# Chunked recurrent attention before two networks: the carried state in three groups of heads instead of four pairs

**Profiler page.** How to read it: one execution, slowest core, us unless ns; L and a number is a source line. 1 busy time by engine, 2 the same in 40 slices (tenths; PEclk the granted TensorE clock), 3 DMA queues, 4 the chain that set the end, 5 groups by cost and what they waited for, 6 DMA issues and landing times.

```text
span 863.8 us, 15379 instructions
## 1 busy us (share of the span) xinstructions
PE 848.7 (98%) x5698; PEld 835.5 (97%) x5698; DVE 635.7 (74%) x1175; ACT 475.9 (55%) x1041; POOL 300.4 (35%) x302
## 2 busy tenths in 40 slices
PE   8799999999999999999999989999999999999997
PEld 8799999999999999999999989999999999999997
DVE  6579767766677677766664468888888888888885
ACT  5345443433433533434335677777777777777775
POOL 4664542222222212322102673333333333333333
PEclk9879999999999999999999999999999999999999
DMA  7292822322323333225003440301010101010000
GB/s 247 72 303 68 267 86 85 130 84 86 130 85 122 127 128 130 91 86 197 1 1 110 134 140 1 115 1 61 9 70 1 65 6 61 10 54 16 6 19 24
DMA packets 30839, 74.07 MB, mean 86 GB/s; under 512 B 3120, under 2 KB 16944, under 8 KB 30768
## 3 DMA queue, kind: packets, MB, share of 16 engines
q1 hardware_dynamic: 30720, 73.07, 24.7%
q10 hardware_dynamic: 48, 0.05, 0.0%
HBM read 61.11 MB, written 11.99 MB: 85 GB/s over the span
## 4 chain that ended last, share of the span: by engine, by line
PE 60%; issue 23%; POOL 13%; ACT 1%; DVE 1%; DMA 1%; POOLq 0%; SPq 0%; ACTq 0%
PE h L555 23%; POOL g_lo L1246 13%; PE acc L565 7%; PE acc L567 7%; PE acc L566 7%; PE x L532 4%; PE s L480 3%; PE x L539 2%; PE x L519 2%; PE s L507 2%; PE s L555 1%; PE acc L635 1%; DMA kvo_s<-kvo 1%; POOLq L1244 0%; PE acc L532 0%
## 5 line engine op out<-in xcount | busy, mean ns | idle before, releaser
L555 PE MATMUL h<-xT,w_in 128*128 128x384 f32 x1536 | 306.7, 342 | 1.3 <-DVE xT L984 1.3
L555 PEld LDWEIGHTS h<-xT,w_in 128*128 128x128 f32 x1536 | 270.4, 191 | 1.6 <-DVE xT L984 1.6
L681 ACT ACTIVATE t_f<-h 128x384 f32<-128x384 f32 x192 | 94.2, 491 | 303.9 <-PE h L555 303.9
L565 PE MATMUL acc<-w_out,g_hi 128*128 128x320 f32 x768 | 243.8, 317 | 4.6 <-POOL g_lo L1246 4.6
L567 PE MATMUL acc<-w_out,g_lo 128*128 128x320 f32 x768 | 237.6, 309 | 0.0
L566 PE MATMUL acc<-w_out,g_hi 128*128 128x320 f32 x768 | 236.5, 308 | 0.0
L1246 POOL TENSOR_TENSOR g_lo<-g_f,g_hi 128x384 fp32r<-128x384 f32 x128 | 131.8, 1029 | 213.5 <-ACT g_hi L681 213.5
L565 PEld LDWEIGHTS acc<-w_out,g_hi 128*128 128x128 f32 x768 | 144.5, 188 | 7.3 <-POOL g_lo L1246 3.1
L999 DVE TENSOR_TENSOR g_f<-h,t_f 128x384 f32<-128x384 f32 x128 | 71.1, 556 | 103.7 <-ACT t_f L681 101.0
L566 PEld LDWEIGHTS acc<-w_out,g_hi 128*128 128x128 f32 x768 | 144.6, 188 | 0.0
L567 PEld LDWEIGHTS acc<-w_out,g_lo 128*128 128x128 f32 x768 | 144.2, 188 | 0.0
(11 more groups left out here) (132 smaller groups left out, 859.0 us busy)
## 6 DMA issues: line engine op xcount, KB each, us to landing
qk_s<-qk SPq DMA_DIRECT2D x24, 512.0 KB, 3.6
kvo_s<-kvo SPq DMA_DIRECT2D x24, 484.0 KB, 4.4
D<-g_dram SPq DMA_DIRECT2D x21, 512.0 KB, 5.5
x_dram<-stage SPq DMA_DIRECT2D x8, 960.0 KB, 7.2
xT<-x_dram SPq DMA_DIRECT2D x8, 960.0 KB, 4.8
eG_b<-e_dram SPq DMA_DIRECT2D x46, 128.0 KB, 5.8
out<-x SPq DMA_DIRECT2D x24, 160.0 KB, 1.8
raw_in<-w1i SPq DMA_DIRECT2D x8, 384.0 KB, 4.5
```

What stands on the lines that cost most here:

```text
L555: last = nc.tensor.matmul(bank[:, 0:BLOCK], w(a), x[:, k, :], start=(n == 0), stop=(n == 7))
L565: nc.tensor.matmul(acc[t][:, 0:DM], g_hi[:, s, r], w_out[:, 0, j, :], start=(j == 0), stop=False)
L681: copy = lambda o, i, **k: nc.scalar.activation(o, i, ACT.Copy, **k)
```

**Starting point.**

| | us |
|---|---|
| median of 3 runs (860.95 to 861.41) | 861.32 |
| profiled execution, its own time | 865.5 |
| span of its trace | 863.8 |
| TensorE busy in the span | 848.7 (98%) |
| VectorE, ScalarE, GpSimd busy | 635.7, 475.9, 300.4 |
| TensorE busy from 120 to 220 us of the trace | 100.00 |
| products of the state `L507`, to `s`, x144 records | 18.3 |
| products `L519`, to `x`, x152 records | 19.9 |

**Computes.**

```python
for t in range(S):            # B, H, S, D = 4, 8, 768, 40
    m_new = maximum(f[t] + m, i[t])
    f_stab, i_stab = exp(f[t] + m - m_new), exp(i[t] - m_new);  m = m_new
    C = f_stab * C + i_stab * outer(v[t], k[t])
    n = f_stab * n + i_stab * k[t]
    y[t] = sigmoid(o[t]) * (C @ q[t]) / maximum(abs(n @ q[t]), 1)
x = y.transpose(0, 2, 1, 3).reshape(3072, 320)
h = x @ w_in;   x = maximum(0.01 * h, h) @ w_out      # w_in 320 x 2048
h = x @ w2_in;  out = (h * cos(h)) @ w2_out
```

**Modification.** The state is held for groups of three heads (3, 3 and 2), one head each 40 rows, as full products in `C`, other heads' blocks included. A masked copy `Cm`, in two buffers, is written by GpSimd and read by the carried products. The queries are loaded a second time, stacked for three heads, from a new input `q3` straight into `qe`, where GpSimd scales them in place; the scales `eG_b` come by three transfers in place of two. A step of the state or of the carried part takes three products in place of four. The update on VectorE is three fused instructions in place of one product and two sums. The scores wait for the new `F_done` (the state updated), the carried products for `C_done` (the state masked).

```diff
-        UNIT_DMAS, DECAY_DMAS = 2, 3
+        UNIT_DMAS, DECAY_DMAS = 3, 4
@@ load_unit_inputs
                 sp.dma_start(qk_s[:, p, :, :, :].rearrange("p a g t -> p (a g t)"),
                              qk[bass.ds(b, 1), c].rearrange("a p n -> (a p) n")).then_inc(done, 16)
+                sp.dma_start(qe[0:PACK * HD, p, :, :].rearrange("p g t -> p (g t)"),
+                             q3[bass.ds(b, 1), c].rearrange("a p n -> (a p) n")).then_inc(done, 16)
                 sp.dma_start(kvo_s[:, p, :], kvo[bass.ds(b, 1), c].rearrange("a p n -> (a p) n")).then_inc(done, 16)
@@ load_unit_scales
-                for e in range(2):
-                    x = e_dram[c, bass.ds(b, 1), PAIRS * e:PAIRS * (e + 1)].rearrange("a h t -> a (h t)")
-                    sp.dma_start(eG_b[64 * e:64 * e + 64, p, :, :].rearrange("p h t -> p (h t)"),
-                                 x.to_broadcast([64, PAIRS * CHUNK])).then_inc(done, 16)
+                for i in range(PACK):
+                    x = e_dram[c, bass.ds(b, 1), i::PACK]
+                    n = len(range(i, HEADS, PACK))
+                    sp.dma_start(eG_b[HD * i:HD * (i + 1), p, 0:n, :], x.to_broadcast([HD, n, CHUNK])).then_inc(done, 16)
@@ unit_scores
-                    pe.wait_ge(C_done, b * (CHUNKS - 1) + c)
+                    pe.wait_ge(F_done, b * (CHUNKS - 1) + c)
@@ unit_state
-                    for g in range(PAIRS):
-                        last = nc.tensor.matmul(score_banks(b, c)[0][:, g * 2 * VD:(g + 1) * 2 * VD],
-                                                kw[:, c % 2, g, :, :].rearrange("p e n -> p (e n)"),
-                                                v_s[:, c % BUFS, g::PAIRS, :], start=True, stop=True)
+                    for g in range(GROUPS):
+                        n, r = group_rows(g), group_cols(g)
+                        last = nc.tensor.matmul(score_banks(b, c)[0][0:n, r],
+                                                kw[:, c % 2, g * PACK * HD:g * PACK * HD + n],
+                                                v_s[:, c % BUFS, PACK * g:min(PACK * (g + 1), HEADS), :].rearrange("p h d -> p (h d)"),
+                                                start=True, stop=True)
@@ unit_carried
-                    for g in range(PAIRS):
-                        nc.tensor.matmul(output_heads(b, c)[:, g::PAIRS, :], qe[0:64 + HD, c % 2, g, :],
-                                         C[0:64 + HD, (c - 1) % 2, g, :, :],
+                    for g in range(GROUPS):
+                        n, r = group_rows(g), group_cols(g)
+                        nc.tensor.matmul(output_bank(b, c)[:, r], qe[0:n, c % BUFS, g, :], Cm[0:n, (c - 1) % 2, r],
                                          start=(g == 0), stop=False, skip_group_check=True)
@@ state (VectorE)
-                    tt(every(new), every(old), eG_b[0:64 + HD, c % BUFS, :, CHUNK - 1:CHUNK].to_broadcast([64 + HD, PAIRS, 2 * VD]),
-                       ALU.mult).then_inc(C_step, 1)
-                    dve.wait_ge(C_step, b * (CHUNKS - 2) + c)
-                    for e in range(2):
-                        last = tt(new[r[e], :, e, :], u[r[e], :, e, :], new[r[e], :, e, :], ALU.add)
-                last.then_inc(C_done, 1)
+                    for g in range(GROUPS):
+                        n, r = group_rows(g), group_cols(g)
+                        last = nc.vector.scalar_tensor_tensor(C[0:n, r], C[0:n, r], eG_b[0:n, c % BUFS, g, CHUNK - 1:CHUNK],
+                                                              u[0:n, r], ALU.mult, ALU.add)
+                last.then_inc(F_done, 1)
@@ GpSimd
-            nc.gpsimd.memset(C[:, :, :, :], 0.0)
-            nc.gpsimd.memset(kw[:, :, :, :, :], 0.0).then_inc(consts, 1)
+            own_heads()      # writes the mask `own`, 128 x 3 x 41, with a memset and two selects
             def carried(c):
-                nc.gpsimd.tensor_tensor(qe[:, c % 2, :, :], q_s[:, c % BUFS, :, :], eG_b[:, c % BUFS, :, :], ALU.mult).then_inc(qe_done, 1)
+                p = c % BUFS
+                for n, g in ((PACK * HD, slice(0, GROUPS - 1)), (group_rows(GROUPS - 1), slice(GROUPS - 1, GROUPS))):
+                    last = nc.gpsimd.tensor_tensor(qe[0:n, p, g, :], qe[0:n, p, g, :], eG_b[0:n, p, g, :], ALU.mult)
+                last.then_inc(qe_done, 1)
 
             def keys(c):
-                dst = kw[:, c % 2, :, :, 0:HD].rearrange("p g e d -> p e g d")
-                k = kn_s[:, c % BUFS, :, :].rearrange("p (e g) d -> p e g d", e=2)
-                f = colb[:, 1, c, :].rearrange("p (e g) -> p e g", e=2)
-                for e in range(2):
-                    last = nc.gpsimd.tensor_tensor(dst[:, e], k[:, e], f[:, e].unsqueeze(2).to_broadcast([P, PAIRS, HD]), ALU.mult)
-                last.then_inc(kw_done, 1)
+                nc.gpsimd.tensor_tensor(kw[:, c % 2, :].rearrange("p (h d) -> p h d", h=HEADS), kn_s[:, c % BUFS, :, :],
+                                        colb[:, 1, c, :].unsqueeze(2).to_broadcast([P, HEADS, HD]), ALU.mult).then_inc(kw_done, 1)
 
+            def own_state(b, c):
+                pool.wait_ge(F_done, b * (CHUNKS - 1) + c + 1)
+                pool.wait_ge(own_step, 3)
+                rows, r = state_parts()[0]
+                heads = lambda x: x.rearrange("p (g n) -> p g n", n=PACK * VD)
+                mask = own[:, :, :].rearrange("p i d -> p (i d)")
+                nc.gpsimd.tensor_tensor(heads(Cm[rows, c % 2, r]), heads(C[rows, r]),
+                                        mask[rows, :].unsqueeze(1).to_broadcast([PACK * HD, GROUPS - 1, PACK * VD]), ALU.mult)
+                rows, r = state_parts()[1]
+                nc.gpsimd.tensor_tensor(Cm[rows, c % 2, r], C[rows, r], mask[rows, 0:r.stop - r.start], ALU.mult).then_inc(C_done, 1)
@@ unit_weights, after the scaling and the mask of unit c
+                if c > 0:
+                    own_state(b, c - 1)
@@ GpSimd, opening
             first_keys(1)
+            own_state(0, 0)
             first_mask(2)
             pool.wait_ge(O_done, 1)
             first_scaled(2)
             second_rates()
             first_keys(2)
+            own_state(0, 1)
             split_in_lo(0)
```

More of the change, by code:

```diff
@@ L37 @@
 PAIRS = HEADS // 2
+PACK, GROUPS = 3, 3
 VD = HD + 1
@@ L71, with build @@
 PROD_FREE = 4
-def build(nc, qk, kvo, ig, fg, w1i, w1o, w2i, w2o, out, g_dram, e_dram, x2_dram):
+def build(nc, qk, q3, kvo, ig, fg, w1i, w1o, w2i, w2o, out, g_dram, e_dram, x2_dram):
     ctx = ExitStack()
@@ L103, in build @@
         D = sb("D", [P, BUFS, HEADS, CHUNK])
-        eG_b = sb("eG_b", [P, BUFS, PAIRS, CHUNK])
+        eG_b = sb("eG_b", [P, BUFS, GROUPS, CHUNK])
         kvo_s = sb("kvo_s", [P, BUFS, KVO])
-        qe = sb("qe", [P, 2, PAIRS, CHUNK])
-        kw = sb("kw", [P, 2, PAIRS, 2, 64])
-        C = sb("C", [P, 2, PAIRS, 2, VD])
+        qe = sb("qe", [P, BUFS, GROUPS, CHUNK])
+        kw = sb("kw", [P, 2, DM])
+        C = sb("C", [P, GROUPS * PACK * VD])
+        Cm = sb("Cm", [P, 2, GROUPS * PACK * VD])
+        own = sb("own", [P, PACK, VD])
         nrm = sb("nrm", [P, 2, HEADS])
@@ L165, in build @@
         O_done = sem("O_done")
-        C_step = sem("C_step")
+        F_done = sem("F_done")
+        own_step = sem("own_step")
         C_done = sem("C_done")
@@ L221, in late, with group_rows, group_cols @@
             return unit(b, c) - TILES + 1
+        def group_rows(g):
+            return min(PACK, HEADS - PACK * g) * HD
+        def group_cols(g):
+            return slice(PACK * VD * g, VD * min(PACK * (g + 1), HEADS))
         def half_cols(k):
@@ L456, in first, with state_parts @@
             return isinstance(b, int) and b == 0 and c < TILES
+        def state_parts():
+            whole = slice(0, group_cols(GROUPS - 2).stop)
+            return ((slice(0, PACK * HD), whole), (slice(0, group_rows(GROUPS - 1)), group_cols(GROUPS - 1)))
         def score_banks(b, c):
@@ L704, in first_state @@
                 act.wait_ge(U_done, 1)
-                act.wait_ge(consts, 4)
-                u = score_banks(0, 0)[0][:, 0:HEADS * VD].rearrange("p (g e d) -> p g e d", g=PAIRS, e=2)
-                for e in range(2):
-                    r = slice(64 * e, 64 * e + HD)
-                    last = copy(C[r, 0, :, e, :], u[r, :, e, :])
-                last.then_inc(C_done, 1)
+                for rows, r in state_parts():
+                    last = copy(C[rows, r], score_banks(0, 0)[0][rows, r])
+                last.then_inc(F_done, 1)
             def column_copy(k, half):
@@ L962, in state @@
                     dve.wait_ge(decays_in[c], decays_loaded(b, c))
-                u = score_banks(b, c)[0][:, 0:HEADS * VD].rearrange("p (g e d) -> p g e d", g=PAIRS, e=2)
-                r = [slice(0, HD), slice(64, 64 + HD)]
-                old, new = C[:, (c - 1) % 2, :, :, :], C[:, c % 2, :, :, :]
+                u = score_banks(b, c)[0]
+                if not first(b, c):
+                    dve.wait_ge(C_done, b * (CHUNKS - 1) + c)
```

(30 more changed lines are left out.)

**Forecast.** TensorE was taken to bound the kernel where the change acts; 861.3 us less 4.5 us for shorter state steps plus 0.8 us for the larger first load gave 857.6 us, range 854.0 to 861.5.

**Outcome.** New time over old: 0.9906, so faster.

The changed kernel takes 853.6 us (853.08 to 854.47) against 861.37 us before; the ratio is 0.9906 with a 95% interval of 0.9883 to 0.9928.

The account below looks back on a forecast made before the run.

Parts of the forecast that it names:

- TensorE alone sets this stretch: From 60 us on, through the first network, TensorE is full and waits for nobody between two steps.
- The 35 steps forecast: Full stretch: some 35 steps (17 updates, 18 carried products) get shorter, giving 3.9 to 4.9 us.
- a step would take 0.71 to 0.74 us: State products on TensorE: three of 123, 123 and 82 columns, 0.11 to 0.14 us less than the 0.85 us before.
- The opening, charged with 0.8 us: First unit's load grows by 180 KB ahead of the values the first scores wait for, adding 0.8 us.
- The masking on GpSimd, charged with nothing: Masking delays the opening's carried product about 1 us, but VectorE is later; GpSimd has room in the main stretch: no charge.
- three fused instructions on VectorE, forecast to cancel: State update: three fused instructions in place of one product and two sums roughly cancel in time.
- The way to be slower: Extra query loads at 41 to 60 us make weights late, TensorE idles at lower clock: near 865 us; slower given 0.11.

**Why the prediction was right in direction and wrong in size.**

The measured cause: the first network with the units between its products, where TensorE never waits, became 7.7 us shorter (382.4 to 374.65 us between two fixed instructions), because the fp32 products of the state take 0.57 us (increment) and 0.62 us (carried part) a unit in place of 0.85 us each. The rest of the kernel came out even, as far as its opening, which varies by 3 us from one execution to the next, lets one see. The times went from 861.37 to 853.6 us.

- **That TensorE alone sets this stretch, so that a step is worth what its instructions take:** right. The kernel before with one product in four left out, 0.213 us for each of 33 steps, became 6.8 us shorter in this stretch, where 7.0 us are the sum, and TensorE waits for nobody there in the traces before and after the change. The 35 steps forecast were 33 by the count between the two marks.
- **That a step would take 0.71 to 0.74 us after the change, 0.11 to 0.14 us less:** this term failed. It measured 0.57 and 0.62 us, so 0.28 and 0.23 us less. The price of 123 columns had been taken from a row of the opening, eight records of 128 columns in 1.09 us, as if 136 ns belonged to the columns. In series of equal products 128 columns took the same 112 ns a record as 82 and 41, and letting the increment stream 128 columns in place of 123 changed its step from 0.57 to 0.58 us. The row of the opening stood between products of 32 and of 40 rows: in alternating series a change from 128 rows to such products cost about 0.17 us each way, and halves of two changes make the 0.2 us that the row had too much. A time from start to start includes the changes at both ends of a group, and only the spacing of records among their own kind is their price.
- **What was really saved:** in series of equal products a record cost the longer of its weight columns and its streamed columns, two cycles of 2.4 GHz for a column and 2 to 5 ns more (112 ns for 128 weight columns, 73 for 80, 139 for 164 streamed). In the carried part the weights are the 128 positions whatever is done, a record costs 112 ns at any stream up to 128 columns, and leaving one product in four away is the gain. In the increment the weights are the keys, which the kernel before padded to 128 columns for two heads of 40. With four unpadded products of two heads the increment took 0.57 us, the same as with three products of three heads. There the gain is the padding, and the count of products is worth nothing (three products of three heads and four of two both load 320 weight columns). The forecast said nothing of the weight columns.
- **The opening, charged with 0.8 us for the larger first load:** it was not seen in the time. The first scores start later, at 7.9 to 8.6 us against 6.7, but with the queries loaded behind the values, and not at all for the first chunk, the kernel took 853.66 us against 853.9 beside it.
- **The masking on GpSimd, charged with nothing:** right. With it left out the kernel took 854.15 us against 853.9 us. The carried product of the opening waits up to 1.08 us for it, and VectorE is later still. The update's three fused instructions on VectorE, forecast to cancel, kept nobody waiting in the first network either.
- **The way to be slower, late weights and a longer lower clock from 41 to 60 us:** it did not come. The DMA engines were as full, and TensorE waited for no weights. Its clock from 44 to 54 us was 1.00, 0.73, 0.77 and 1.00 in four profiles of the changed kernel, against 0.58 in the one of the kernel before.
- **The range:** the low end, 854.0 us, was drawn around the 136 ns. That the time came to lie only 0.4 us below it says little, as the opening varies by more; the price of a step was off by a factor of two. The view of the unit steps from 250 to 285 us also held 16 records of 41 columns:

```profile
268.63 1.87 PE L532 MATMUL x<-kvo_s,D 128*128 128x41 f32 x16
270.33 1.63 PE L555 MATMUL h<-xT,w_in 128*128 128x384 f32 x8
```

That is 1.70 us or 106 ns each, as long as those of 82. A time that doesn't change when the columns double points to a bound by the other operand, and should have put 106 ns for 123 columns among the rivals. By it a step would have been 6 x 0.106 = 0.64 us, and the forecast of the stretch 33 x 0.21 = 6.9 us.

**What to carry to other kernels.**

Price an fp32 product by the longer of its weight columns and its streamed columns, and look for padding in the weights first: zero columns that only align a head to a partition cost the same as full ones, and packing them can give what merging products seems to give. Take the price of a record from a group that stands between products of the same number of rows, and from the starts of its records and not from a count of records in a window. And where an opening has slack on one engine, ask what its earlier end runs into: here an opening that ended 6 us sooner met a VectorE that was late in the next stretch, and in one profile the fallen clock took about twice what the waits did (5.2 us beside 2.6).

**What the runs showed that was not expected.**

- A change between fp32 products of 128 rows and of 32 or 40 rows costs about 0.17 us each way on TensorE (14 records in 1.91 us with 32 rows and 1.95 us with 40, in place of 1.56); a change between 128 and 80 rows costs nothing that shows (1.56 us).
- The same kernel's opening varied from 58.4 to 61.5 us among four profiles while the 374.65 us behind it repeated within 0.01 us. TensorE's granted clock varies with it: from 24 to 34 and from 44 to 54 us it was 0.66 and 0.73 in the profile with the longest opening (61.5 us), and 0.93 and 1.00 in the one with the shortest (58.4 us). In the profile of the kernel before, with 63.35 us, it was 0.66 and 0.58. That the clock is the cause, and what lets it fall at one time or another, was not tested.
- A wait of TensorE of 1.8 us with another of 0.7 us, in a stretch where it was otherwise busy, was followed by a granted clock of 0.50 for six us and more: with the opening shortened, the stretch behind it took 382.4 us in place of 374.65, with only 2.6 us of waits in it. The same kernel with waits of 2.1 and 0.7 us had 0.73 in the six us behind them and took 379.5 us; with one split of weights moved the waits were 1.1 and 0.7 us, the clock stayed at 1.00 and the stretch took 377.2 us.
